# The passes of two adjacent up blocks issued in turns, each to its own pair of PSUM banks

### What is the reference?

```python
# softmax over the K = 7 taps of each token and head
w = np.exp(weight_gen - np.max(weight_gen, axis=-1, keepdims=True))
w = w / (np.sum(w, axis=-1, keepdims=True) + 1e-09)
# causal convolution of x (4, 4096, 192) with the taps of its own token, 8 heads of 24 channels
x = np.einsum('bshk,bskhg->bshg', w, x_unf).reshape(16384, 192)
# gated feed-forward, d_ff = 1536
g = x @ w_gate
silu = g * (1.0 / (1.0 + np.exp(-g)))
out = (silu * (x @ w_val)) @ w_out
```

### What does the change do?

The body of `up` is cut into single passes (`up_pass`), and its waits on the inputs and on the banks move to `up_waits`, which is called with pass 0 of a slot. In all groups but the first, slots (0,1), (5,6), (7,8) and (10,11) are made by `up_twice`: four passes of the first slot, then five times one pass of the first and one of the second, then the last four of the second. The matmuls, their operands and their number stay. The wait of the second slot for its banks now stands behind the fifth pass of the first slot rather than behind its ninth, and the last pass of the first slot is the thirteenth of the eighteen rather than the ninth. The programs of the other engines are not changed.

```diff
--- before.py
+++ after.py
@@ -105,6 +105,9 @@
     (((7, 1), (8, 0)),),
 ]
 LAST_RUNS = (((8, 1), (9, 0)), ((9, 1), (10, 0)), ((10, 1), (11, 0)), ((11, 1),))
+
+IN_TURNS = (0, 5, 7, 10)
+LEAD = 4
 OUT_SLOT = 1
 LATE_RUN_SLOT = 2
 RING = 4
@@ -131,6 +134,7 @@
 WC = 4
 WCOLS = F // WC
 DOWN_PIECES = 6
+UP_PASSES = 9
 DOWN_ROWS = MT // DOWN_PIECES
 UP_PIECES = 3
 
@@ -497,8 +501,7 @@
                         last = nc.tensor.transpose(dst[:, t], src[rows, :], ident[rows, rows])
                 last.then_inc(xt_ready, 1)
 
-            def up(n, j, par, first, behind_first_pass=()):
-
+            def up_waits(n, j, par, first):
                 if j == 0 and first:
                     pe.wait_ge(xt_hi_done, 1)
                 elif j == 0 and n < PE_GROUPS:
@@ -510,7 +513,7 @@
                     c = j * P // WCOLS
                     if c > 0:
                         pe.wait_ge(weights_lo, c)
-                q, b = slot(n, j), bank(n, j)
+                q = slot(n, j)
                 if first and j == PE_XT_SLOT + 1:
                     pe.wait_ge(hid_done, q)
                 elif first and j == PE_XT_SLOT + 2:
@@ -519,49 +522,60 @@
                     pe.wait_ge(xt_split, 2)
                 elif j > 0 or not first:
                     pe.wait_ge(hid_done, q - 1)
-                cols = slice(j * P, (j + 1) * P)
-
-                def both(w, x, i, start=False, stop=False):
-
-
-                    upper = i if n < PE_GROUPS else (1, 0, 2)[i]
-                    g = nc.tensor.matmul(gate_ps[b], w[LOWER, i, cols], x[par][LOWER, i, :], start=start, stop=stop)
-                    v = nc.tensor.matmul(value_ps[b], w[UPPER, i, cols], x[par][UPPER, upper, :],
-                                         start=start, stop=stop)
-                    if stop:
-                        g.then_inc(gate_ready, 1)
-                        v.then_inc(value_ready, 1)
+
+                if first and j == 0:
+
+                    pe.wait_ge(first_lo, len(DIFF_BANKS))
+
+            def up_pass(n, j, par, first, at):
+
+
 
                 opening = first and j == 0
-                if opening:
-
-                    pe.wait_ge(first_lo, len(DIFF_BANKS))
-                both(up_hi, x_hi, 0, start=True)
-                for run in behind_first_pass:
-                    down(run)
-                both(up_lo, x_hi, 0)
-                if opening:
+                if at == 0:
+                    up_waits(n, j, par, first)
+                elif opening and at == 2:
                     pe.wait_ge(first_swap, SWAPS // 2)
-                both(up_hi, x_hi, 1)
-                both(up_lo, x_hi, 1)
-                if opening:
+                elif opening and at == 4:
                     pe.wait_ge(x_twin, 1)
-                both(up_hi, x_hi, 2)
-                both(up_lo, x_hi, 2)
-                if opening:
+                elif opening and at == 6:
                     pe.wait_ge(xt_split, 1)
-                elif j == 0 and n >= PE_GROUPS:
+                elif j == 0 and n >= PE_GROUPS and at == 6:
                     pe.wait_ge(got[par][1], 16 * GETS * (n // 2))
-                both(up_hi, x_lo, 0)
-                if opening:
+                elif opening and at == 7:
 
                     for piece in range(EARLY_PIECES + 1, PE_PIECES):
                         difference(piece)
                     pe.wait_ge(first_swap, SWAPS)
-                both(up_hi, x_lo, 1)
-                if opening:
+                elif opening and at == 8:
                     pe.wait_ge(x_twin, 2)
-                both(up_hi, x_lo, 2, stop=True)
+                low_x = at >= 2 * UP_PIECES
+                i = at - 2 * UP_PIECES if low_x else at // 2
+                w, x = up_lo if at % 2 and not low_x else up_hi, x_lo if low_x else x_hi
+                cols, b = slice(j * P, (j + 1) * P), bank(n, j)
+                start, stop = at == 0, at == UP_PASSES - 1
+                upper = i if n < PE_GROUPS else (1, 0, 2)[i]
+                g = nc.tensor.matmul(gate_ps[b], w[LOWER, i, cols], x[par][LOWER, i, :], start=start, stop=stop)
+                v = nc.tensor.matmul(value_ps[b], w[UPPER, i, cols], x[par][UPPER, upper, :],
+                                     start=start, stop=stop)
+                if stop:
+                    g.then_inc(gate_ready, 1)
+                    v.then_inc(value_ready, 1)
+
+            def up(n, j, par, first, behind_first_pass=()):
+                for at in range(UP_PASSES):
+                    up_pass(n, j, par, first, at)
+                    if at == 0:
+                        for run in behind_first_pass:
+                            down(run)
+
+            def up_twice(n, j, par, first):
+
+                for at in range(UP_PASSES + LEAD):
+                    if at < UP_PASSES:
+                        up_pass(n, j, par, first, at)
+                    if at >= LEAD:
+                        up_pass(n, j + 1, par, first, at - LEAD)
 
             def down_waits(n, j, half, first):
 
@@ -628,7 +642,10 @@
                     if j == LATE_RUN_SLOT:
                         up(n, j, par, first, runs)
                         continue
-                    up(n, j, par, first)
+                    if j in IN_TURNS and not first:
+                        up_twice(n, j, par, first)
+                    elif j - 1 not in IN_TURNS or first:
+                        up(n, j, par, first)
                     for at, run in enumerate(runs):
                         if first and (j, at) == (PE_XT_SLOT, len(runs) - 1):
 
```

### What did one profiled run look like?

One profiled execution on the slowest core, in us unless ns is written; L12 is line 12 of the kernel. 1 busy time (PEld: TensorE's weight loads), 2 busy tenths in 40 slices (PEclk: granted clock), 3 DMA queues, 4 the chain that ended last, 5 costly groups with the idle time before them and its releaser, 6 DMA issues.

```text
span 1256.6 us, 31920 instructions
## 1 busy us (share of the span) xinstructions
PE 1238.2 (99%) x13107; PEld 1092.3 (87%) x13107; DVE 984.5 (78%) x1350; ACT 532.9 (42%) x893; POOL 6.6 (1%) x14
## 2 busy tenths in 40 slices
PE   6999999999999999999999999999999999999998
PEld 4888888888888888888888888888888888888887
DVE  8998778787787778787787777887788877878743
ACT  6543354344434444343353344543345334344433
POOL 0000000000000000000000000000000000100000
PEclk9999999999999999999999999999999999999999
DMA  9122444422444423444323444134443234442230
GB/s 295 62 56 78 121 108 120 121 68 77 112 108 120 97 64 95 121 108 121 78 74 105 108 122 112 50 93 121 110 120 76 76 104 108 121 117 61 53 82 14
DMA packets 88856, 124.28 MB, mean 99 GB/s; under 512 B 7152, under 2 KB 57072, under 8 KB 88560
## 3 DMA queue, kind: packets, MB, share of 16 engines
q1 hardware_dynamic: 88688, 122.05, 36.7%
HBM read 85.85 MB, written 36.18 MB: 97 GB/s over the span
## 4 chain that ended last, share of the span: by engine, by line
PE 95%; DVE 2%; DMA 2%; SPq 0%; ACT 0%; issue 0%; DVEq 0%; ACTq 0%
PE ps L528 60%; PE ps L587 34%; DMA x_lo<-flipped_lo 1%; PE ps L529 1%; DMA flipped_hi<-turned_hi 1%; DVE attn L838 0%; DVE prod L833 0%; SPq L437 0%; SPq L431 0%; DMA probs<-in_weight_gen 0%; DVE hid_lo L877 0%; ACT turned_hi L768 0%; PE ps L647 0%; DVE up_lo L919 0%; DVE probs L989 0%
## 5 line engine op out<-in xcount | busy, mean ns | idle before, releaser
L751 ACT ACTIVATE silu<-ps 128x512 f32<-128x512 f32 x384 | 230.1, 599 | 592.7 <-PE ps L528 592.5
L587 PE MATMUL ps<-down_w,hid_hi 64*128 64x384 f32 x3072 | 456.0, 355 | 0.0
L528 PE MATMUL ps<-x_hi,up_hi 64*128 64x512 f32 x1152 | 448.2, 389 | 1.0 <-DVE up_lo L919 0.7
L529 PE MATMUL ps<-x_hi,up_hi 64*128 64x512 f32 x1152 | 448.3, 389 | 0.0
L529 PE MATMUL ps<-x_hi,up_lo 64*128 64x512 f32 x1152 | 446.1, 387 | 0.0
L528 PE MATMUL ps<-x_hi,up_lo 64*128 64x512 f32 x1152 | 446.1, 387 | 0.0
L939 DVE TENSOR_TENSOR hid<-ps,silu 128x512 f32<-128x512 f32 x384 | 263.7, 687 | 206.5 <-PE ps L529 134.6
L587 PE MATMUL ps<-down_w,hid_lo 64*128 64x192 f32 x3072 | 385.2, 247 | 0.0
L528 PE MATMUL ps<-x_lo,up_hi 64*128 64x512 f32 x1152 | 322.9, 386 | 3.0 <-DMA x_lo<-flipped_lo 3.0
L529 PE MATMUL ps<-x_lo,up_hi 64*128 64x512 f32 x1152 | 322.9, 386 | 0.0
L587 PEld LDWEIGHTS ps<-down_w,hid_lo 64*128 64x128 f32 x3072 | 292.9, 187 | 9.2 <-DVE hid_lo L877 0.2
(11 more groups left out here) (70 smaller groups left out, 334.6 us busy)
## 6 DMA issues: line engine op xcount, KB each, us to landing
slab<-in_x SPq DMA_DIRECT2D x29, 960.0 KB
x_hi<-flipped_hi SPq DMA_DIRECT2D x60, 384.0 KB, 5.0
x_lo<-flipped_lo SPq DMA_DIRECT2D x60, 384.0 KB, 7.0
out<-out_sb SPq DMA_DIRECT2D x31, 384.0 KB, 2.4
flipped_hi<-turned_hi SPq DMA_DIRECT2D x120, 96.0 KB, 2.0
flipped_lo<-turned SPq DMA_DIRECT2D x120, 96.0 KB, 2.0
probs<-in_weight_gen SPq DMA_DIRECT2D x1, 2912.0 KB, 17.1
slab<-in_x SPq DMA_DIRECT2D x2, 840.0 KB
```

The costliest lines, as they stand in the source:

```text
L528: g = nc.tensor.matmul(gate_ps[b], w[LOWER, i, cols], x[par][LOWER, i, :], start=start, stop=stop)
L529: v = nc.tensor.matmul(value_ps[b], w[UPPER, i, cols], x[par][UPPER, upper, :], start=start, stop=stop)
L587: last = nc.tensor.matmul(down_ps[:, place(t), 0:width], part[rows, t * P:(t + 1) * P], down_w[rows, j, 0:width], start=enters and (j, hal ...
L751: nc.scalar.activation(silu[j % 2][:], gate_ps[bank(n, j)], ACT.Silu).then_inc(silu_done, 1)
```

### What were the times without the change?

| | before |
|---|---|
| median of 3 runs | 1259.29 us (1258.99 to 1259.39) |
| profiled execution, its own time | 1258.35 us |
| its span | 1256.6 us |
| TensorE matmul busy | 1238.2 us (99%) |
| VectorE busy | 984.5 us (78%) |
| ScalarE busy | 532.9 us (42%) |
| chain that ended last | PE 95%, DVE 2%, DMA 2% |
| granted TensorE clock | 1.0 |

### What was expected?

TensorE's own sequence, busy for 99% of the span, was taken as the limit. Added waits of 7 x 0.96 + 24 x 0.05 + 1 = 8.9 us, taken as 7.7 us for slack, gave 1267 us, range 1256 to 1273 us.

### Faster or slower?

New time over old: 1.0121, so slower.

| | before | after |
|---|---|---|
| median | 1259.14 us (1258.73 to 1259.39, 4 runs) | 1274.38 us (1273.90 to 1274.78, 4 runs) |
| ratio, 95% interval | | 1.0121 (1.0106 to 1.0135) |
| span of the profiled execution | 1256.6 us | 1272.7 us |

A forecast was written before the change was run, and what follows sets the result against it.

The forecast's parts named there:

- the change of banks: Turns between bank pairs on TensorE: a change of banks costs the same as staying, so a gain of 0.
- The strongest way to the other side: Each of some 13 changes in a pair saves 14 ns: 22.6 us back, about 1244 us; faster by over 0.2%: 0.13.
- the longest wait: Slot 1 waits for hid of slot 11 behind a softmax step in slot 10: about 0.96 us, some 7 times.
- when the banks are due: Slot 1's first pass due behind five passes of slot 0, at 637.41 us; before, it began at 638.32 us.
- the groups without a softmax step: Slot 1 in the other 24 groups: hid and pass come at the same time, 0 to 0.1 us each.
- one microsecond: Group 1, where VectorE has more convolution steps, may add 1 us.
- the discount for slack: Whole kernel: slack elsewhere may take up part of the summed 8.9 us, so 7.7 us was taken.

### Why was the prediction right in its direction and wrong in its size?

The kernel took 1274.38 us where 1259.14 was measured before; 1267 us had been forecast, with a range to 1273.

**The main cause.** With two slots in turns, the second wants its banks four passes (0.91 us) earlier, and the first gives its results four passes later. VectorE's product of the slot that had the banks (hid, silu times the value bank, whose end frees them) then comes too late for the weight load of the second slot's first pass. The trace shows 43 loads held by it, for 19.8 us in all, where there were 2 for 0.5 us; a little of each wait is hidden, and compared place by place slots (0,1) alone lost 10.1 us from group 4 on. The runs bear it out as a cause: with two softmax steps moved away from in front of hid of slot 11 and nothing else changed, the kernel took 1268.19 us, 6.2 us less; with the second slot begun two passes later, 1261.31 us; with only slots (0,1) in turns, 1260.24 us.

**Right: the change of banks gives nothing.** The forecast counted a gain of 0. This was read from the one place of the kernel before where a slot follows a slot, 0.23 us from pass to pass as within a slot. After the change the eighteen passes of slots 7 and 8 still take 4.09 us in group 16, with nine changes of bank pair rather than one. The strongest way to the other side, 14 ns saved at each change and 1244 us, isn't there at all. It was also priced too high: it counted 13 changes in a pair, and the order of the passes has nine, which at 14 ns would be 15.6 us and not 22.6.

**Right: where the longest wait arises, and on what.** The forecast had slot 1 wait for hid of slot 11, and that product moved by 0.91 us. It ended 1.19 us behind the first pass of slot 0 before and 2.10 us behind it after, in group 16. The dependence on the softmax step came as forecast too: with that step moved away the loss fell from 1.15 to 0.15 us.

**Wrong: when the banks are due.** The forecast set the end of hid against the start of slot 1's matmul. But the wait stands in front of the weight load, and that starts one pass (0.23 us) earlier. In the kernel before this could be read:

```profile
638.10 0.18 PEld L528 LDWEIGHTS ps<-x_hi,up_hi 64*128 64x128 f32 x1
```

This is the load for the matmul of 638.32 us. The deadline for slot 1 in turns was so not 637.41 but 637.18 us, less 0.05 us from the end of the product to the start of the load. That made the load 1.24 us late and the loss 1.15 us, not 0.96, where a softmax step stands in front, and 0.15 us and not 0 to 0.1 in the others. The kernel with only slots (0,1) in turns shows the deadline by itself: there nothing put hid of slot 11 off, and it was due to end at 637.46 us, 0.05 us behind the forecast's deadline. Each of the six groups lost 0.24 us. The loss in the groups without a softmax step counts more: 21 groups at 0.15 us are 3.2 us, where 24 at 0.05 us, 1.2 us, had been counted. The longer loss came six times and not seven, as the group behind the first softmax step (group 1) is ordered differently and lost only 0.26 us there. 6.9 us stand against the 6.7 of the forecast.

The Trainium skill, on the page "TensorE: Matmul & The Clock Gate", section "Step-by-step: what each phase is for", says that loads are pulled ahead of matmuls in flight while the matmuls stay in order, so that the next weights load while the present pass runs. The traces agree: in the steady passes each load starts with the pass in front of its own, as the one at 638.10 us does with the matmul of 638.09 us.

**Wrong: the other pairs were not looked at.** Only the deadline of slots (0,1) was worked out. In the six groups that have the sum and the reciprocal of the softmax in slot 7, the product of slot 9 came late for slot 11, 0.35 to 0.37 us each, 2.2 us in all. In group 16 after the change, the load was due at 678.97 us and started at 679.40:

```profile
678.66 0.69 DVE L956 TENSOR_TENSOR hid<-ps,silu 128x512 f32<-128x512 f32 x1
```

```profile
679.40 0.18 PEld L558 LDWEIGHTS ps<-x_hi,up_hi 64*128 64x128 f32 x1 [0.47 <-DVE hid L956]
```

Slots (5,6) lost 1.34 us in group 1 and 0.05 us in each of six others. For group 1 one microsecond had been set in all; it lost 2.2 us, and groups 1 to 3 lost 2.6 us, 0.6 us of them in a wait for a DMA of the high parts of x ahead of group 3 that the kernel before had not.

**Wrong: the discount for slack.** The forecast added its waits up to 8.9 us and took off 1.2 for slack elsewhere. From group 4 on there is none: the slots behind such a wait took as long as before, to 0.01 us, and gave nothing back, so the six losses of 1.15 us went into the end in full. It is different in groups 2 and 3, where slot 0 waits for a DMA of the low parts of x: with only slots (0,1) in turns they took 1.15 us less than before, about what group 1 had lost, and with all four pairs slots (0,1) of group 2 took 0.26 us less.

Between the 7.7 us forecast and the 16.2 us between the two traces lie 8.5 us: 2.0 for the groups without a softmax step in front, 0.2 for the six behind one, 2.2 for slots (10,11), 1.9 for slots (5,6) and the first three groups beyond the one microsecond, 1.2 for the discount, and 1.0 for runs and the time ahead of group 0. So the deadline that was set one pass too late made 2.2 us of the miss, net of the long wait that was counted once too often, and the places that were not worked out made 4.1 us.

The kernel without turns in slots (0,1) bears out that the other places count: it took 1266.11 us, 7.0 us above before. By its trace slots (10,11) lost 2.1 us in the six groups, groups 1 to 3 2.2 us, and slot 1 1.5 us.

What stays open is a small part. The runs of down passes behind slots (0,1) in groups 7, 11, 19 and 23 differ by up to 0.6 us between two traces, in both directions. Where they are longer, a weight load of theirs waits for the low part of hid (0.53 us in group 23 after the change); why that comes later in one trace than in another, no run looked into. What sets the 0.23 us of a pass wasn't tried either; only the bank isn't what does it.

### What carries over to other kernels?

Before work is put in turns on a saturated engine, make for every place a row of two times: when each freed buffer is wanted, and when its last reader ends. Both move, and by the same number of passes towards each other (four here). Take the first time from the start of the weight load and not of the matmul. Do it for each group that differs in its side work, since one step of VectorE of 1 us in one group of four made over a third of the loss. Whether another order of banks gains anything can be read before it is built, wherever the kernel already changes banks once.

### What did the runs show of the hardware?

- A weight load that is held up loses first the 0.23 us by which it runs ahead of its own matmul, and then makes the next matmul late: with the load 0.24 us late, the matmul of slot 1 started 0.01 us later than usual and the next 0.11 us more, 0.34 us behind it. The six places with 0.32 to 0.33 us of lateness lost 0.24 to 0.26 us each, in three kernels alike, those with 1.24 us lost 1.15, and those with 0.24 us lost 0.15: about 0.09 us of a lateness is hidden. In slots (10,11) 0.42 us of lateness cost 0.33 to 0.37 us. The waits of the matmuls list only 7 late places of the changed kernel; those of the load queue list 43.
- Passes of 512 columns that add to the same bank and passes that alternate between two pairs of banks come at the same distance, 0.227 us, to within 1 ns over eighteen passes.
